# Blank rows in slot order, row splits between weight pieces, planning moved, merged r and k transfers

### What is the reference?

```python
def _attn_ref(r, k, v, w, u):                       # B=4, H=8, S=768, D=48
    for t in range(S):
        kt, vt, rt = (k[:, :, t], v[:, :, t], r[:, :, t])
        cur = np.einsum('bhd,bhe->bhde', u[None] * kt, vt)
        y[:, :, t] = np.einsum('bhd,bhde->bhe', rt, state + cur)
        state = w[None, :, :, None] * state + np.einsum('bhd,bhe->bhde', kt, vt)
    return y

def _moe_ref(x, w_gate, w_val, w_out):              # x 3072x384, d_ff 1536
    gate = 1.0 / (1.0 + np.exp(-(x @ w_gate)))
    return gate * (x @ w_val) @ w_out

def _moe2_ref(x, expert_emb, tau, w1, w2):          # 8 experts, w1 8x384x1024
    xn = x / (np.linalg.norm(x, axis=-1, keepdims=True) + 1e-06)
    en = expert_emb / (np.linalg.norm(expert_emb, axis=-1, keepdims=True) + 1e-06)
    logits = xn @ en.T / tau
    expert_idx = np.argmax(logits, axis=1)
    probs = softmax(logits)                         # gate_w: probs of the chosen expert
    for e in range(E):
        mask = expert_idx == e
        h = np.maximum(x[mask] @ w1[e], 0.0)
        out[mask] = gate_w[mask, None] * (h @ w2[e])
    return out
```

### What does the change do?

Four things are changed. (1) The host lays out turned r and k as one array `rkt` and r and k by tokens as one array `rk`, so that one transfer replaces two and each partition's 4 KB (or 3 KB) stands together in DRAM; semaphores count 16 for them instead of 32. (2) ScalarE issues the transfers of tiles 0, 1 and 2 in order; SyncE waits until tile 1's turned r and k have landed, and then issues tile 2's v and the weights. (3) The blank rows are written one slot at a time, each ahead of that slot's rows, instead of seven in a row ahead of the rows of slot 2; the plan gets two more VectorE instructions, which find the row of each slot's blank rows. (4) `plan_first` (VectorE) and `plan_constants` (GpSimd) move from ahead of the last group's hidden steps to behind the fifth and third of them, and for slot 2 VectorE makes the lo parts of the rows between the pieces 4, 5, 6 of expert 1's weights instead of behind all of them.

```diff
             return early_inputs(T) if is_early(T) else (r_tok, k_raw, v_in)
+        def token_pair(T):
+
+            if is_early(T):
+                at = (T - 1) * TILE_ROOM
+                return first_room[:, at:at + 2 * DM].rearrange("p (a n) -> p a n", a=2)
+            return rk_in[:, :, 0:DM]
+
         def odd_input(T):
             return early_odd(T) if is_early(T) else v_odd
...
         def raw_arrival(T):
             if T == 2:
-                return raw_third, 32
-            return raw_loaded[T % TPB % 2], (T // 2 + 1 - (T > 2 and T % 2 == 0)) * 32
+                return raw_third, 16
+            return raw_loaded[T % TPB % 2], (T // 2 + 1 - (T > 2 and T % 2 == 0)) * 16
         def arrival(T):
-            return (rk_early[T - 1], 32) if is_early(T) else (rk_loaded, 32 * max(1, T - 1))
+            return (rk_early[T - 1], 16) if is_early(T) else (rk_loaded, 16 * max(1, T - 1))
         def arrival_v(T):
             return (v_early[T - 1], 32) if is_early(T) else (v_loaded, 32 * max(1, T - 1))
+        def fetch_turned(eng, T):
+            eng.dma_start(raw_input(T), rkt[T]).then_inc(raw_arrival(T)[0], 16)
+
+        def fetch_tokens(eng, T):
+            eng.dma_start(token_pair(T), rk[T]).then_inc(arrival(T)[0], 16)
+
         def fetch(eng, b, c, waits=True):
             T = b * TPB + c
-            batch = lambda a: a[b:b + 1]
-            ts = slice(c * P, (c + 1) * P)
             if waits:
                 eng.wait_ge(rk_scaled, T - 1)
-            for i, a in enumerate((rt, kt)):
-                eng.dma_start(raw_input(T)[:, i, :, :], batch(a)[:, :, :, ts].rearrange("a q p t -> p (a q) t")
-                              ).then_inc(raw_arrival(T)[0], 16)
+            fetch_turned(eng, T)
             if waits:
                 before = 1 if T == TPG else T
                 eng.wait_ge(rk_step, before * 2 - 1)
                 eng.wait_ge(k_tok_ready, before)
-            for a, dst in zip((r, k), tile_inputs(T)):
-                eng.dma_start(dst[:, :, :], batch(a)[:, ts, :, :].rearrange("a p h d -> (a p) h d")
-                              ).then_inc(arrival(T)[0], 16)
+            fetch_tokens(eng, T)
         def fetch_v(eng, b, c, waits=True):
...
             fetch_v(sp, 0, 1, waits=False)
             sp.dma_start(enc[:, :], emb).then_inc(small_in, 16)
             sp.dma_start(tiny[0:E, 0:1], tau.partition_broadcast(E)).then_inc(small_in, 16)
-            fetch(sp, 0, 2, waits=False)
+            sp.wait_ge(*raw_arrival(1))
             fetch_v(sp, 0, 2, waits=False)
             def load_pieces(names):
...
                 for q in range(2):
                     sp.wait_ge(scattered[q], 16 * (NT // 2 + 1))
-            def pad(e, done):
-                to = bass.ds(sp.value_load(pad_row_i[0:1, e:e + 1], min_val=0, max_val=E * REG), P)
+            def pad(s, done):
+                to = bass.ds(sp.value_load(pad_row_i[0:1, s:s + 1], min_val=0, max_val=E * REG), P)
                 sp.dma_start(routed[to, :], pad_rows).then_inc(done, 16)
             sp.wait_ge(pad_row, 2)
...
             sp.wait_ge(plan_slots, 1)
             load_rows(sp, 1, all_scattered)
             load_slot(1, range(RING))
-            for e in range(1, E):
-                pad(e, pads_out)
             for k in range(1, E):
                 s = k + 1
                 def rows_free():
                     sp.wait_ge(toks_kept, s)
                     sp.wait_ge(x_turned, s * KC)
-                    if k == 1:
-                        sp.wait_ge(pads_out, 16 * (E - 1))
+                    sp.wait_ge(pads_out, 16 * k)
                 if k > 1:
                     load_slot(k, range(RING))
+                pad(s, pads_out)
                 load_rows(sp, s, rows_free)
                 load_slot(k, range(RING, EPC))
             last = last_slot(sp)
...
                 g.tensor_tensor(lo, raw, hi.bitcast(F32), ALU.subtract).then_inc(piece_done_pool, 1)
             def step(b, half, G, ahead):
-                if not ahead:
-                    plan_constants()
                 for f in range(1, FC):
                     if ahead:
                         attention(*att_of(b, half, f - 1))
                     hidden_step(G, f)
+                    if not ahead and f == 2:
+                        plan_constants()
                     if G == 0:
                         for kind, j in pieces_at(POOL_LO_AT, f):
                             make_lo(kind, j)
...
                 s_.copy(o_rows[:, 0:n, c * P:(c + 1) * P], ps[:, BT, 0:n * P].rearrange("p (t n) -> p t n", t=n)
                         ).then_inc(o_copied, 1)
-            for c in range(2):
-                fetch(act, 0, c, waits=False)
+            for fetch_part, T in ((fetch_turned, 0), (fetch_tokens, 0), (fetch_turned, 1), (fetch_tokens, 1),
+                                  (fetch_turned, 2), (fetch_tokens, 2)):
+                fetch_part(act, T)
             act.wait_ge(small_in, 48)
             s_.activation(x2[0:E, 0:DM], enc[:, :], ACT.Square, accum_out=tiny[0:E, 1:2]).then_inc(en_squares, 1)
...
                 plan_link(ve.scalar_tensor_tensor(out=rows_s[:, :, :], in0=to_tiles(slot_e), scalar=float(REG), in1=cols[:, :, :],
                                                   op0=ALU.mult, op1=ALU.add))
                 ve.tensor_copy(first_of[:, 1:LAST + 1], slot_e)
+                plan_link(ve.scalar_tensor_tensor(out=pad_f, in0=slot_e, scalar=float(REG), in1=slot_n, op0=ALU.mult, op1=ALU.add))
+                ve.tensor_copy(pad_row_i[:, 1:LAST + 1], pad_f)
                 plan_link(ve.scalar_tensor_tensor(out=rows_s[:, :, :], in0=rows_s[:, :, :], scalar=float(-E * REG), in1=here_s[:, :, :],
                                                   op0=ALU.add, op1=ALU.mult))
                 ve.tensor_scalar(first_row[:, 1:LAST + 1, :], rows_s[:, :, :], float(E * REG), None, ALU.add).then_inc(plan_slots, 1)
...
                 ve.tensor_scalar(slot_row[:, E:TAB], rows_f, float(E * REG), None, ALU.add).then_inc(plan, 1)
             def step(b, half, G, ahead):
-                if not ahead:
-
-                    plan_first()
                 for f in range(1, FC):
                     hidden_step(G, f)
+                    if not ahead and f == 4:
+                        plan_first()
                     if ahead:
                         attention(*att_of(b, half, f - 1), 1 - half)
                     if G == 0:
...
                     put(b, G, half, 2)
                     dve.wait_ge(place_step, (G * TPG + 2) * 4 + 3)
-                    ve.tensor_copy(pad_row_i, filled[0:1, :]).then_inc(pads_ready, 1)
+                    ve.tensor_copy(pad_row_i[:, 0:1], filled[0:1, 0:1]).then_inc(pads_ready, 1)
                     scale(G, half, 2)
             def make_lo(kind, j):
...
             split_expert(range(2), EW, 1)
             for c in range(KC):
                 rows_lo(1, c)
-            split_expert(range(2, EPC), EW, 1)
+            split_expert(range(2, W1P), EW, 1)
+            for i in range(W1P, EPC):
+                if i - W1P < KC:
+                    rows_lo(2, i - W1P)
+                split_piece(i, EW, 1)
             for k in range(E):
                 s = k + 1
-                if k + 1 < E:
-                    if k > 0:
-                        dve.wait_ge(o_psum, s * KC)
-                        split_expert(range(W1P, EPC), (k + 1) % 2 * EW, k + 1)
+                if 0 < k < E - 1:
+                    dve.wait_ge(o_psum, s * KC)
+                    split_expert(range(W1P, EPC), (k + 1) % 2 * EW, k + 1)
                     rows_lo(s + 1, 0)
                 for i in range(W1P):
                     if k + 2 < E:
                         if i == 0:
                             dve.wait_ge(eh_psum, (s + 1) * EC)
                         split_piece(i, k % 2 * EW, k + 2)
-                    if k + 1 < E and i < KC - 1:
+                    if 0 < k < E - 1 and i < KC - 1:
                         rows_lo(s + 1, i + 1)
                 if k == E - 2:
                     plan_more()
...
     B, H, S, D = inputs['r'].shape
     inputs = dict(inputs)
-    for name in ('r', 'k'):
-        pairs = _np.zeros((B, H // 2, 2, HP, S), _np.float32)
-        pairs[:, :, :, :D, :] = inputs[name].transpose(0, 1, 3, 2).reshape(B, H // 2, 2, D, S)
-        inputs[name + 't'] = pairs.reshape(B, H // 2, P, S)
+    pairs = _np.zeros((2, B, H // 2, 2, HP, S), _np.float32)
+    for i, name in enumerate(('r', 'k')):
+        pairs[i, :, :, :, :D, :] = inputs[name].transpose(0, 1, 3, 2).reshape(B, H // 2, 2, D, S)
+    inputs['rkt'] = pairs.reshape(2, B, H // 2, P, S // P, P).transpose(1, 4, 3, 0, 2, 5).reshape(B * S // P, P, 2, H // 2, P)
     for name in ('r', 'k', 'v'):
         inputs[name] = inputs[name].transpose(0, 2, 1, 3)
+    inputs['rk'] = _np.stack([inputs[name].reshape(B * S // P, P, H * D) for name in ('r', 'k')], axis=2)
     w_cols = _np.ones((2, HP, H // 2), inputs['w'].dtype)
```

(13 more changed lines are left out.)

### What does the profiler show before the change?

How to read it: one execution, slowest core, us unless ns; L and a number is a source line. 1 busy time by engine, 2 the same in 40 slices (tenths; PEclk the granted TensorE clock), 3 DMA queues, 4 the chain that set the end, 5 groups by cost and what they waited for, 6 DMA issues and landing times.

```text
span 819.7 us, 18112 instructions
## 1 busy us (share of the span) xinstructions
PE 793.3 (97%) x7340; PEld 765.6 (93%) x7340; DVE 448.2 (55%) x1103; ACT 275.7 (34%) x582; POOL 369.8 (45%) x388
## 2 busy tenths in 40 slices
PE   6899999999999999999999999999979999999996
PEld 6789999999999999999999999999879999999996
DVE  5667665455456545546455545238467646766740
ACT  1334232232233213223323213344515335434441
POOL 3577354436417515615534542323316246336533
PEclk8799999999999999999999999999969999999999
DMA  9944213202302212211320200321665435443301
GB/s 269 304 152 143 62 49 97 65 27 84 91 31 89 62 51 80 80 41 57 95 61 34 91 2 21 107 76 42 194 206 179 155 110 171 161 149 133 112 24 53
DMA packets 78582, 82.06 MB, mean 100 GB/s; under 512 B 5419, under 2 KB 76209, under 8 KB 78496
## 3 DMA queue, kind: packets, MB, share of 16 engines
q1 hardware_dynamic: 72464, 69.39, 27.4%
q0 software_dynamic: 3344, 9.65, 3.2%
q10 hardware_dynamic: 2688, 1.84, 0.8%
HBM read 69.63 MB, written 11.49 MB: 99 GB/s over the span
## 4 chain that ended last, share of the span: by engine, by line
PE 85%; DVE 5%; issue 3%; POOL 2%; DMA 2%; SPq 1%; ACT 1%; ACTq 0%; POOLq 0%; DVEq 0%
PE ps L1575 36%; PE ps L1596 17%; PE ps L1641 11%; PE ps L1664 11%; PE ps L1497 2%; PE ps L1680 2%; PE ps L1520 2%; PE ps L1504 1%; PE ps L1528 1%; PE ps L1604 1%; DMA rk_in<-in_k 1%; PE ps L1690 1%; PE ps L1534 1%; DVE weights L1234 1%; POOL weights L714 1%
## 5 line engine op out<-in xcount | busy, mean ns | idle before, releaser
L1575 PE MATMUL ps<-x_groups,weights 128*128 128x384 f32 x1728 | 318.4, 339 | 3.3 <-POOL weights L714 1.8
L1575 PEld LDWEIGHTS ps<-x_groups,weights 128*128 128x128 f32 x1728 | 299.1, 189 | 5.9 <-issue 2.3
L743 POOL TENSOR_TENSOR hT<-gate,hT 128x384 fp32r<-128x384 f32 x96 | 104.8, 1095 | 131.5 <-ACT hT L877 126.1
L1596 PE MATMUL ps<-weights,hT 128*128 128x392 f32 x864 | 160.8, 344 | 0.0
L1596 PEld LDWEIGHTS ps<-weights,hT 128*128 128x128 f32 x864 | 152.5, 188 | 0.4
L794 POOL TENSOR_TENSOR hT<-first_room,hT 128x256 fp32r<-128x256 f32 (+8 forms) x72 | 80.3, 1120 | 118.3 <-ACT hT L953 117.9
L1249 DVE TENSOR_TENSOR gate<-ps,gate 128x384 f32<-128x384 f32 x96 | 53.5, 557 | 129.6 <-PE ps L1575 122.4
L1641 PE MATMUL ps<-x_groups,weights 128*128 128x256 f32 (+8 forms) x648 | 112.4, 331 | 0.0
L1641 PEld LDWEIGHTS ps<-x_groups,weights 128*128 128x128 f32 x648 | 106.0, 189 | 1.9 <-ACT x_groups L943 0.2
L1664 PE MATMUL ps<-hT,weights 128*128 128x256 f32 (+7 forms) x576 | 106.9, 343 | 0.8 <-POOL hT L794 0.6
L1664 PEld LDWEIGHTS ps<-hT,weights 128*128 128x128 f32 x576 | 98.1, 198 | 3.2 <-POOL hT L794 1.6
(11 more groups left out here) (228 smaller groups left out, 930.6 us busy)
## 6 DMA issues: line engine op xcount, KB each, us to landing
staged<-in_moe_w SPq DMA_DIRECT2D x32, 384.0 KB, 4.0
h_f<-in_moe_w SPq DMA_DIRECT2D x16, 384.0 KB, 5.0
A_room<-in_moe_w SPq DMA_DIRECT2D x16, 384.0 KB, 4.9
rk_raw<-in_rt SPq DMA_DIRECT2D x21, 256.0 KB, 3.5
rk_raw<-in_kt SPq DMA_DIRECT2D x21, 256.0 KB, 3.8
weights_room<-routed SPq DMA_DIRECT2D x27, 192.5 KB, 2.6
v_in<-in_v SPq DMA_DIRECT2D x22, 192.0 KB, 2.3
rk_in<-in_r SPq DMA_DIRECT2D x21, 192.0 KB, 2.4
```

Source lines behind the costliest of these rows:

```text
L743: g.tensor_tensor(hT_lo[:, f, :], gate[:, f % 2, :], hT_hi[:, f, :].bitcast(F32), ALU.subtract).then_inc(hlo_ready, 1)
L1575: ins = te.matmul(ps[:, bank[f % 2], 0:GT], wt[:, c, fs], x[:, half, c, :], start=(c == 0 and m == 0), stop=(c == KC - 1 and m == 2))
L1596: ins = te.matmul(ps[:, BX2[i], 0:XW], h[:, f, ts], wt[:, f, :], start=(f == 0 and m == 0), stop=(f == FC - 1 and m == 2))
```

### What were the times without the change?

| | |
|---|---|
| time, median of 3 | 820.45 us |
| the profiled execution's own time | 821.44 us |
| its span | 819.7 us |
| TensorE busy (PE) | 793.3 us (97%) |
| VectorE (DVE) / ScalarE (ACT) / GpSimd (POOL) busy | 448.2 / 275.7 / 369.8 us |
| packets of DMA, volume | 78582, 82.06 MB |
| mean granted TensorE clock | 0.979 |

### Faster or slower?

Faster: a run takes 0.93% less time than it did.

The changed kernel takes 812.72 us, the median of 6 runs (811.79 to 814.74), against 819.9 us for the kernel before on the same chip (6 runs, 817.62 to 821.74). The ratio is 0.9907, with a 95% interval of 0.9884 to 0.9931. That is 7.6 us less; the two medians differ by 7.2 us. The execution that the profile shows took 811.94 us, with a span of 810.2 us.

The account below looks back on a forecast made before the run. TensorE, busy 97% of the span, was taken as the bound, so only its gaps and slow stretches could shrink. Terms summed to 15 us: 820.45 - 15 = 805.4 us, named as 806.5 us for a possible late wait, range 801 to 813.5 us.

Parts of the forecast that it names:

- Slot 2: At slot 2 of the experts, TensorE's waits for rows (2.6 us) and lo part (4.2 us) and 4.8 us of lost clock go: 11.6 us.
- Given back later: A new late wait, place not named, may give back some of the 15 us: 806.5 us instead of 805.4 us.
- The way to a slower kernel: Each slot's rows wait 3.42 us for their blank write; TensorE loses 24 us over seven slots, about 829 us; slower: 0.03.
- The added plan instructions: In the plan, the two added instructions cost 0.3 us, off the critical path.
- Planning moved: At the start of the last group, moving planning away removes a 1.5 us wait for VectorE's gate.
- The first transfers: At the start, tile 1's turned k lands sooner, ending VectorE's 4.30 us idle; the first hidden step follows; counted as 2 us.

### Why the kernel gained 7.6 us and not 14

The main cause of the measured gain is slot 2 of the experts. From slot 1's long run of products to slot 2's took 31.2 us before and 19.6 us after, 11.6 us less, and VectorE's new order there (slot 2's lo rows made between the weight pieces) is enough for most of it: with the seven blank writes put back in a row it still took only 21.6 us. Of the 14 us that were forecast 7.6 us came. The largest loss is at slot 3, where TensorE now waits for VectorE and then runs at half clock: 4.4 us. With slot 3's lo rows moved ahead of the late weight pieces these 4.4 us are gone from the trace, and the kernel took 809.49 us, 0.9856 of the kernel before, where the whole change alone took 0.9907. On the same chip the changed kernel with only its two added plan instructions moved, which keeps slot 3's wait (2.58 us), took 811.27 us, 0.9874: the times alone do not separate those two, the traces do.

The 812.72 us lie 0.8 us inside the forecast's range of 801 to 813.5 us and 6.2 us above the 806.5 us that it named. The range held; the sum did not.

**Slot 2, forecast 11.6 us less: right.** The forecast added the waits for rows (2.6 us) and for their lo part (4.2 us) and 4.8 us of half clock; all three went. But it took two parts of the change together as one cure: blank rows written slot by slot, and slot 2's lo rows made between the weight pieces (the mixed order). With the lo rows put back behind all pieces, slot 2's stretch took 25.8 us, so the blank rows' order alone brings 5.4 us of the 11.6. With the seven blank writes back in a row it took 21.6 us, 9.7 us less than before, and the 1.95 us to the full gain were half clock brought along from slot 1. The two overlap: with either one undone, the whole kernel kept its gain within the intervals (0.9913 and 0.9907).

**Given back later, forecast about 1 us: wrong, and the step that failed.** The forecast called it "a new late wait" and gave it no mechanism. TensorE reached slot 3's turn near 621 us, 13.7 us sooner than before (620.9 against 634.6), but VectorE was through the late four pieces of expert 2 only 6.3 us sooner (622.92 against 629.25 us). It does them ahead of slot 3's lo rows, which came at 623.06 us. TensorE waited 2.85 us, and the granted clock was 0.50 behind it. These are rows of the changed kernel in stretches of 2 us (length, PE busy, PE loads, VectorE, ScalarE, GpSimd, granted clock, DMA share, GB/s):

```profile
620.00:622.00 2.00, 0.88 (x5) 0.47 (x3) 1.93 (x4) 0.53 (x1) 1.70 (x2) 1.00 0.48 120
622.00:624.00 2.00, 0.28 (x2) 0.28 (x3) 1.85 (x3) 0.00 (x0) 0.32 (x1) 0.78 0.85 276
624.00:626.00 2.00, 2.00 (x8) 1.87 (x8) 1.97 (x4) 0.52 (x1) 0.00 (x0) 0.50 0.94 277
```

The levels 1.00 and 0.50 are 2.4 and 1.2 GHz. The Trainium skill, in "TensorE: Matmul & The Clock Gate", section "What's actually happening", states these two levels, and the trace agrees. The same 24 products took 6.04 us there and 5.11 us one turn later.

Why were the pieces not sooner? The chain of work that ends at this wait goes back from the late pieces (issued at 610.36 us) over the loads of slot 3's rows (607.70 us) and its blank write (604.59 us) to VectorE, which had waited until 599.75 us for slot 2's turned rows between expert 1's pieces. So both new parts lie on it, and the runs give their shares only in part. With the blank writes one slot ahead, TensorE's wait shrank from 2.85 to 1.48 us; 1.1 us more came because the clock stayed at 1.00 behind it, in the one execution that was traced. With slot 2's lo rows behind all pieces the loss at slot 3 was zero, but TensorE came there 7.4 us later, and VectorE was through the pieces at the same time (622.84 us). So what the mixed order adds to the delay stays open. With VectorE's order changed for slot 3 alone, the loss was zero with both delays still in place: that order is what makes TensorE wait.

**The way to a slower kernel, 3.42 us for a blank write at each of seven slots: it did not come.** At slot 3 the row loads were issued 3.1 us behind the blank write, but SyncE reads the rows' addresses in that time whether it waits or not. Against the kernel with the blank writes one slot ahead the write cost the queue 1.4 us, 1.1 us of them to issue it and 0.3 us for its landing. At slot 4 the queue waited 3.9 us for TensorE's turns, longer than for its write, and from slot 3 to the end all eight kernels take 173.7 or 173.8 us. The Trainium skill, in "DMA: Bandwidth & Descriptors", section "Anatomy of one DMA — SWDGE (gpsimd) path", says that a transfer's signal comes only once the last byte is confirmed in the target memory, and that HBM is the heaviest target; it tells this of transfers that GpSimd issues. The profile has 3.42 us before and 2.89 us after for SyncE's write of 128 rows to `routed` in DRAM, and a median of 2.5 us for loads of the same size from it into SBUF, the on-chip memory. The order agrees; how much of it is the confirmation no run here shows.

**The added plan instructions, forecast 0.3 us off the critical path: wrong on both.** They last 0.15 and 0.61 us, and stand ahead of the signal that releases SyncE's loads. Expert 1's first pieces come later by that, VectorE does two of them ahead of slot 1's lo rows, and TensorE, which had no wait there before, waits 1.14 us. With the two instructions behind the signal the wait was 0.47 us, and the stretch 0.7 us shorter. In all slot 1 lost 1.7 us. The other 1.0 us appears with the first transfers alone as well: the same pieces took 3.8 to 4.1 us from issue to VectorE's first work on them in all seven kernels with the new first transfers, and 3.2 us in the one trace of the kernel before. Why is open.

**Planning moved, forecast 1.5 us: right, with 1.8 us.** The wait for `gate` is gone, and the last group's hidden steps have no gap. In the kernel with the first transfers alone, where planning stands as before, the wait of 1.5 us is there.

**The first transfers, forecast 2 us: wrong.** Alone they bring 0.7 us (ratio 0.9991, 0.9980 to 1.0003), which is not clear of zero. Tile 1's turned k did come sooner, and VectorE began with it at 10.78 us instead of 13.93 us. But the idle time that this ended was not on the way to the first products of the gated layer. The chain to them before went over tile 0's k by tokens, which landed at 10.80 us, and then over GpSimd, VectorE and TensorE (start, duration, what):

```profile
2.40 8.40 DMA rk_in<-in_k
```

After the change the first decay factors arrived 1.4 us later (VectorE starts at 4.13 us instead of 2.77 us), and behind them the chain holds work of the engines and no transfer. The first products of the gated layer started at 33.96 us instead of 34.14 us. In the pair of traces they then ran faster:

```profile
34.14 8.07 PE L1575 MATMUL ps<-x_groups,weights 128*128 128x384 f32 x36 [1.28 <-POOL weights L714]
```

```profile
33.96 6.48 PE L1586 MATMUL ps<-x_groups,weights 128*128 128x384 f32 x36 [0.76 <-DVE x_groups L1138]
```

The clock had fallen in the one (0.57 and 0.58 from 34 to 38 us) and not in the other (1.00). That the change does this is not shown: of seven executions with the new first transfers, six show 6.5 us and one 8.07 us, with starts from 32.95 to 34.54 us, and the kernel before has a single trace. The Trainium skill, in "TensorE: Matmul & The Clock Gate", section "What's actually happening", says that how many matmuls run at the low clock differs from run to run of one kernel. These executions of kernels alike in their start agree.

Summed: -0.7 (start), -1.8 (planning: 34.4 us for the last group's hidden steps instead of 36.2 us), +1.7 (slot 1), -11.6 (slot 2), +4.4 (slot 3) gives -8.0 us, against the -7.6 us measured. The two traces themselves differ by 9.5 us, since their starts happen to differ by more than the medians do.

### What carries over to other kernels?

When a stall is taken away, all that came behind it is wanted sooner by the whole amount: follow each engine in program order to the next place where it must deliver, and compare its slack there with the time gained. Here VectorE had by estimate 4.6 us of slack at slot 3 (the pieces were split at 629.25 us and the first lo rows take 0.7 us more, and TensorE came at 634.6 us), its pieces came 6.3 us sooner, and TensorE 13.7 us sooner: 2.8 us short, the wait that came.

Two cures for one wait are not added: undo each alone before crediting either. And before a wait for a short write on a queue is given its whole landing time, look at what the queue does meanwhile: here 3.1 us from the write to the next loads cost 0.3 us, and issuing the write 1.1 us.

### What was not expected of the hardware?

The merged arrays (4 KB of turned r and k together in DRAM, where rows of 512 bytes stood) took the packets from 78582 to 56054 and, with the new order of the first transfers, raised what the DMA engines moved from 289 to 323 GB/s over the first 34 us. With these two parts alone (328 GB/s there) the time hardly moved: 820.24 against 820.7 us.

A wait of about 1.2 us can cost more than itself. With the blank writes in a row, slot 1's wait was 1.23 us and the granted clock then 0.50 from 584 to 590 us: the 54 products took 8.21 us instead of 6.26 us. Behind a wait of 1.76 us in the kernel with the blank writes a slot ahead the clock stayed at 1.00, and they took 6.25 us.
